# Rank-32 token mixing: the parts of t summed before they are split, one matmul per token tile

## The diff under test

U_st holds the high of U twice and then its low twice, so that PSUM's partitions 0 to 63 and 64 to 127 hold the two parts of t, each in two copies. ScalarE copies the lower half's partner across (`t1_shift`), VectorE sums the two (`t1_sum`), ScalarE makes the sum's high in partitions 0 to 63 (`t1_high`), VectorE its low in 64 to 127 (`t1_low`). V is one tile with high and low in alternate blocks of 32 partitions, and one matmul per token tile remains. In the second batch all six token tiles and their additions stand behind `group(0, 3)` and `group_low(0, 3)`, where three stood ahead of them; in the first batch VectorE's new `head` (the sum) stands ahead of attention's `group`.

```diff
--- before.py
+++ after.py
@@ -441,8 +441,8 @@
 
                 def split_U():
 
-                    highs = [U_st[:, :, 2 * i * RANK:(2 * i + 1) * RANK] for i in range(2)]
-                    lows = [U_st[:, :, (2 * i + 1) * RANK:(2 * i + 2) * RANK] for i in range(2)]
+                    highs = [U_st[:, :, i * RANK:(i + 1) * RANK] for i in range(2)]
+                    lows = [U_st[:, :, (2 + i) * RANK:(3 + i) * RANK] for i in range(2)]
                     for high in highs:
                         nc.gpsimd.tensor_copy(high, U_raw[:, :, :]).then_inc(U_split, 1)
                     for i in range(2):
@@ -452,11 +452,15 @@
 
                 def split_V():
 
-                    V_hi, V_lo = (q_lo[:, at, :].rearrange("r (t p) -> r t p", p=P) for at in (4, 5))
+                    V_st = q_lo[:, 4, :].rearrange("r (t p) -> r t p", p=P)
                     own = V_raw[:, :].rearrange("r (p t) -> r t p", t=NT)
-                    nc.gpsimd.tensor_copy(V_hi, own).then_inc(V_split, 1)
+                    nc.gpsimd.tensor_copy(V_st, own).then_inc(V_split, 1)
                     pool.wait_ge(V_split, 1)
-                    nc.gpsimd.tensor_tensor(V_lo, own, V_hi.bitcast(F32), ALU.subtract).then_inc(V_split, 1)
+                    for i in (1, 3):
+                        low = slice(i * RANK, (i + 1) * RANK)
+                        nc.gpsimd.tensor_tensor(V_st[low, :, :], own[low, :, :], V_st[low, :, :].bitcast(F32),
+                                                ALU.subtract).then_inc(V_split, 1)
+                        pool.wait_ge(V_split, 2 + i // 2)
 
                 for G in range(GPP):
                     if not (first_pair and G < 2):
@@ -672,16 +676,18 @@
                 for t in range(TPP):
                     if t + 2 < TPP or not last_pair:
                         rowmax(g, t + 2)
+                    if last_pair and t == TPP - 1:
+                        mix[0]()
                     if t % GT == GT - 1 and not (first_pair and t // GT == 0):
                         group(t // GT - 1)
                     if last_pair and t == TPP - 1:
-                        mix[0]()
+                        mix[1]()
                     low(t, 0)
                     low(t, 1)
                     if first_pair and t == 0:
                         first_link(LAST)
                 if last_pair:
-                    mix[1]()
+                    mix[2]()
                     group(GPP - 1)
 
             over_pairs(dve, body)
@@ -874,7 +880,7 @@
             x_area.append(sb(f"x_area{e}", [P, (2 * NT - 1) * DM]))
             w2_raw.append(sb(f"w2_raw{e}", [P, DM]))
         uT = sb("uT", [P, KD, S])
-        sb("wt1_area", [P, KD, S])
+        wt1_area = sb("wt1_area", [P, KD, S])
         sb("U_rows", [P, NT * RANK])
         for i in range(2):
             sb(f"a_area{i}", [P, BLOCKS, 2, P])
@@ -893,7 +899,8 @@
 
         tmp2, tmp1 = (h[:, e, :].rearrange("p (k c) -> p k c", k=2) for e in range(2))
         snap = V_raw[:, 0:GW]
-        V_hi, V_lo = (q_lo[:, at, :] for at in (4, 5))
+        V_st = q_lo[:, 4, :]
+        t_full = wt1_area[0:2 * RANK, 1, 0:DM]
         t1 = q_lo[:, 6:8, :].rearrange("p g s -> p (g s)")[:, 0:B * DM].rearrange("p (b c) -> p b c", b=B)
         t1_bank = acc[0][:, :]
         t2_hi, t2_lo = (a[:, 3:3 + NR, :] for a in (x_hi, x_lo))
@@ -906,6 +913,8 @@
                           for at in (4, 6))
 
         tok_mm = sem("tok_mm")
+        tok_shifted = sem("tok_shifted")
+        tok_summed = sem("tok_summed")
         wt_in = [sem(f"wt{i}_in") for i in (1, 2)]
         wt_hi_made = sem("wt_hi_made")
         wt1_made = sem("wt1_made")
@@ -1160,8 +1169,7 @@
                     pe.wait_ge(exp_done, NPAIR * TPP)
                 elif t == 4:
                     pe.wait_ge(p_lo, NPAIR * TPP * 2)
-                nc.tensor.matmul(mix_bank(m)[:, :], V_hi[:, cols], t1[:, b, :], start=True, stop=False)
-                nc.tensor.matmul(mix_bank(m)[:, :], V_lo[:, cols], t1[:, b, :], start=False, stop=True).then_inc(mix_mm, 1)
+                nc.tensor.matmul(mix_bank(m)[:, :], V_st[:, cols], t1[:, b, :], start=True, stop=True).then_inc(mix_mm, 1)
 
             def token_first(cc, t):
 
@@ -1296,10 +1304,8 @@
                 group(0, 1)
                 token_first_low(1)
                 group(0, 2)
-                for t in range(GT):
-                    token_second_low(1, t)
                 group(0, 3)
-                for t in range(GT, NT):
+                for t in range(NT):
                     token_second_low(1, t)
                 for g in range(len(GROUPS)):
                     group(1, g)
@@ -1426,12 +1432,18 @@
                 act.wait_ge(prod_done, BLOCKS * woven(n) + 1)
                 nc.scalar.activation(snap, up_bank(n, 0), ACT.Copy).then_inc(snap_done, 1)
 
+            def t1_shift(b):
+
+                act.wait_ge(tok_mm, b + 1)
+                nc.scalar.activation(t_full, t1_bank[2 * RANK:4 * RANK, :], ACT.Copy).then_inc(tok_shifted, 1)
+
             def t1_high(b):
-                act.wait_ge(tok_mm, b + 1)
-                nc.scalar.activation(t1[:, b, :], t1_bank, ACT.Copy).then_inc(tok_hi_made, 1)
+                act.wait_ge(tok_summed, b + 1)
+                nc.scalar.activation(t1[0:2 * RANK, b, :], t_full, ACT.Copy).then_inc(tok_hi_made, 1)
 
             def head():
                 a_high(0)
+                t1_shift(0)
                 t1_high(0)
 
             def tail():
@@ -1450,6 +1462,7 @@
                     block_high(t)
                 group_high(0, 1)
                 a_high(1)
+                t1_shift(1)
                 t1_high(1)
                 for t in range(GT, NT):
                     uT_copy(0, t)
@@ -1610,10 +1623,13 @@
 
             c11, c12, c21, c22 = (c_block(i, k) for i in range(2) for k in range(2))
 
+            def t1_sum(b):
+                dve.wait_ge(tok_shifted, b + 1)
+                nc.vector.tensor_tensor(t_full, t1_bank[0:2 * RANK, :], t_full, ALU.add).then_inc(tok_summed, 1)
+
             def t1_low(b):
                 dve.wait_ge(tok_hi_made, b + 1)
-                low = slice(2 * RANK, 4 * RANK)
-                nc.vector.tensor_tensor(t1[low, b, :], t1_bank[low, :], t1[low, b, :].bitcast(F32),
+                nc.vector.tensor_tensor(t1[2 * RANK:4 * RANK, b, :], t_full, t1[0:2 * RANK, b, :].bitcast(F32),
                                         ALU.subtract).then_inc(tok_made, 1)
 
             def first_sums():
@@ -1628,6 +1644,9 @@
                 t_block(tmp1, block_of(1, 0), tmp1)
 
             def head():
+                t1_sum(0)
+
+            def middle():
                 t1_low(0)
 
             def tail():
@@ -1648,13 +1667,12 @@
                 for t in range(GT, NT):
                     block_low(t)
                 group_low(0, 1)
+                t1_sum(1)
                 a_low(1, 0)
                 t1_low(1)
                 group_low(0, 2)
-                for t in range(GT):
-                    add_mix(1, t)
                 group_low(0, 3)
-                for t in range(GT, NT):
+                for t in range(NT):
                     add_mix(1, t)
                 w2_low(0)
                 group_low(1, 0)
@@ -1724,7 +1742,7 @@
                 for k in range(NT):
                     add_down(NCH - 1, k)
 
-            return head, tail, rest
+            return head, middle, tail, rest
 
         return sync, gpsimd, scalar, vector, tensor
 
@@ -1777,8 +1795,8 @@
 
             @block.vector
             def _(dve):
-                head, tail, rest = mix_part[3](dve)
-                heads_part[3](dve, (head, tail))
+                head, middle, tail, rest = mix_part[3](dve)
+                heads_part[3](dve, (head, middle, tail))
                 rest()
 
             @block.tensor
```

## The computation

```python
def _moe_ref(x, U, V, w_ch1, w_ch2):        # x: 2 x 768 x 512, U: 768 x 32, V: 32 x 768
    xt = x.transpose(0, 2, 1)
    h = xt @ U @ V
    u = x + h.transpose(0, 2, 1)
    ch = np.maximum(u @ w_ch1, 0.0) @ w_ch2
    return (u + ch).astype(np.float32)
```

## Where the time went without the edit

| | |
|---|---|
| time, median of 3 runs | 761.1 us (760.86 to 763.4) |
| profiled execution: time, span | 762.35 us, 759.9 us |
| TensorE matmul busy | 750.5 us, 99% |
| VectorE busy | 553.0 us, 73% |
| ScalarE busy | 387.0 us, 51% |
| GpSimd busy | 266.8 us, 35% |
| granted TensorE clock | 1.0 |
| chain that ended last | PE 94%, DVE 3%, the rest 1% each or less |

### Profiler output for the unedited kernel

One profiled execution on the slowest core, in us unless ns is written; L12 is line 12 of the kernel. 1 busy time (PEld: TensorE's weight loads), 2 busy tenths in 40 slices (PEclk: granted clock), 3 DMA queues, 4 the chain that ended last, 5 costly groups with the idle time before them and its releaser, 6 DMA issues.

```text
span 759.9 us, 12488 instructions
## 1 busy us (share of the span) xinstructions
PE 750.5 (99%) x4187; PEld 677.5 (89%) x4187; DVE 553.0 (73%) x865; ACT 387.0 (51%) x708; POOL 266.8 (35%) x280
## 2 busy tenths in 40 slices
PE   8989999999999999999999999999999999999998
PEld 8979999999999889888898889988988989889986
DVE  4788999999999777676677555556955556975554
ACT  4678888888888655343363222344440354423410
POOL 1351332233577522312565212234461244423000
PEclk9999999999999999999999999999999999999999
DMA  9824453444534013422111022111201111251002
GB/s 296 194 69 131 135 144 100 119 114 104 127 92 121 1 57 115 142 88 72 56 56 56 29 70 69 56 56 56 83 29 56 55 57 56 79 171 56 28 29 83
DMA packets 64043, 66.65 MB, mean 88 GB/s; under 512 B 6400, under 2 KB 53824, under 8 KB 64000
## 3 DMA queue, kind: packets, MB, share of 16 engines
q1 hardware_dynamic: 63856, 66.05, 30.5%
q10 hardware_dynamic: 144, 0.03, 0.0%
HBM read 42.27 MB, written 4.72 MB: 62 GB/s over the span
## 4 chain that ended last, share of the span: by engine, by line
PE 94%; DVE 3%; POOL 1%; ACT 1%; DMA 1%; issue 1%; SPq 0%; DVEq 0%; ACTq 0%
PE bank L1272 30%; PE bank L1250 25%; PE back L800 8%; PE back L814 4%; PE front L718 4%; PE back L816 4%; PE front L721 4%; PE bank L1176 2%; PE bank L1191 2%; PE bank L1222 2%; PE front L742 2%; PE back L825 1%; PE bank L1202 1%; PE back L778 1%; PE bank L1145 1%; DMA q_raw<-in_q_dram 1%
## 5 line engine op out<-in xcount | busy, mean ns | idle before, releaser
L1412 ACT ACTIVATE qT_hi<-h 128x768 fp32r<-128x768 f32 x52 | 44.0, 846 | 221.8 <-DVE h L1609 168.7
L1272 PE MATMUL bank<-w_hi,kT_hi 128*128 128x512 f32 x336 | 133.2, 396 | 0.0
L1272 PE MATMUL bank<-w_lo,qT_hi 128*128 128x512 f32 x336 | 132.6, 395 | 0.0
L1272 PE MATMUL bank<-w_hi,qT_hi 128*128 128x512 f32 x336 | 131.5, 391 | 0.1
L1250 PE MATMUL bank<-bc_lo,a_hi 128*128 128x384 f32 x364 | 122.5, 337 | 0.0
L1250 PE MATMUL bank<-bc_hi,a_hi 128*128 128x384 f32 x364 | 122.4, 336 | 0.0
L1250 PE MATMUL bank<-bc_hi,a_lo 128*128 128x384 f32 x364 | 121.8, 335 | 0.0
L1609 DVE TENSOR_TENSOR h<-bank,h 128x384 f32<-128x384 f32 x130 | 69.5, 551 | 53.5 <-PE bank L1250 53.5
L1084 POOL TENSOR_TENSOR a_raw<-a_raw 128x256 f32<-128x256 f32 x26 | 24.6, 945 | 235.6 <-DMA a_raw<-in_moe_w_ch_dram 235.6
L1597 DVE SCALAR_TENSOR_TENSOR kT_hi<-h,qT_hi 128x768 fp32r<-128x768 f32 x52 | 63.7, 1225 | 55.0 <-ACT qT_hi L1412 54.9
L656 DVE TENSOR_TENSOR pT_lo<-back,pT_hi 128x384 fp32r<-128x384 f32 x192 | 97.9, 551 | 5.4 <-ACT pT_hi L553 2.7
(11 more groups left out here) (172 smaller groups left out, 1406.4 us busy)
## 6 DMA issues: line engine op xcount, KB each, us to landing
a_raw<-in_moe_w_ch_dram SPq DMA_DIRECT2D x56, 256.0 KB, 3.1
w_raw<-in_moe_w_ch_dram SPq DMA_DIRECT2D x56, 256.0 KB, 2.7
Q<-qT_hi SPq DMA_DIRECT2D x64, 96.0 KB, 2.2
K<-kT_hi SPq DMA_DIRECT2D x64, 96.0 KB, 2.2
q_raw<-in_q_dram SPq DMA_DIRECT2D x8, 384.0 KB, 6.6
k_raw<-in_k_dram SPq DMA_DIRECT2D x8, 384.0 KB, 7.0
Q<-qT_lo SPq DMA_DIRECT2D x32, 96.0 KB, 2.1
K<-kT_lo SPq DMA_DIRECT2D x32, 96.0 KB, 2.1
```

The source lines that it names most:

```text
L1272: last = nc.tensor.matmul(acc[k][:, :], y[hs_at(n)][:, e, k * P:(k + 1) * P], w[n % 2][:, e, :], start=(start and i == 0), stop=(stop and ...
L1412: nc.scalar.activation(hs_hi[0][:, e, :], h[:, e, :], ACT.Relu).then_inc(hs_hi_made, 1)
```

## On the chip

Run time stayed within half a per cent, up by 0.22%.

The changed kernel takes 763.12 us (median of 12 runs, 761.94 to 764.58) against 761.17 us before (median of 12): ratio 1.0022, 95% interval 1.0015 to 1.003. It is slower by 1.95 us, where 761.9 us, 0.8 us more than the 761.1 us known then, was forecast. TensorE has 12 matmuls less (4,187 became 4,175) and 0.9 us less busy time (750.5 us became 749.6 us); the span of the profiled execution is 762.4 us.

What follows compares the result with a forecast made beforehand. The prediction took TensorE (99% busy) to bound the kernel, with VectorE setting the order where the change acts. Its terms, 0.4 - 1.4 + 1.8 = 0.8 us later than 761.1 us, gave 761.9 us, range 759.2 to 763.4.

Steps and rivals of the forecast that it cites:

- No gain from 12 matmuls less: Both batches: 12 matmuls fewer free 2.8 us of TensorE, half per batch; the first batch's 1.4 us become waiting.
- Second batch, group(0, 3) 1.4 us earlier but three additions of 0.6 us more ahead of the second weights' low, 0.4 us net: Second batch, path to down: group(0, 3) loses three token tiles ahead, -1.4 us; three more additions before w2_low, +1.8 us.
- First batch, 0.7 us for the sum less 0.34 us of idle time, some 0.4 us: First batch, VectorE before group(0, 0): the sum pushes everything 0.7 us back, idle 0.34 us absorbs half, start 0.4 us later.
- The shift stays to the end: After down starts: TensorE has hardly any slack, so the 0.8 us delay remains to the kernel's end.
- The rival that DMA traffic slowed TensorE: Second batch, behind the w2_low wait: DMA traffic, not idle time, lowers the clock; raised with the experiments, no chance given.
- its slower end: Both batches: added passes exposed, 1.3 us each, with three additions behind, 764.1 us; slower by over 0.5% given 0.03.

## Looking back

### Why the prediction was right in direction and short in size

**The main cause.** The change takes matmuls from TensorE where VectorE decides when it goes on. What was saved became a wait of 1.9 us for the low of the second weights, which stands on VectorE behind six additions, and behind this wait TensorE's granted clock fell from 1.00 to 0.50 (2.4 to 1.2 GHz) for over three microseconds: 1.57 us of the profiled execution's loss. With that low put ahead of the additions the kernel took 760.35 us; with the wait filled by ten matmuls whose result nothing reads, and the start behind it unchanged, 762.07 us, where the changed kernel took 763.12 us.

**No gain from 12 matmuls less: right.** The prediction took the 2.8 us of TensorE as lost to waiting, since VectorE sets the order. The traces bear it out: of the five stretches measured from 200 us to the last matmul none became shorter.

**Second batch, group(0, 3) 1.4 us earlier but three additions of 0.6 us more ahead of the second weights' low, 0.4 us net: right.** The stretch from the first product of the first batch with the first weights to the first product with the second weights grew from 17.68 to 18.06 us. With the order of the second batch alone changed in the kernel before, and no sum, it was 18.08 us.

**First batch, 0.7 us for the sum less 0.34 us of idle time, some 0.4 us: mis-sized.** The first products with the first weights (group(0, 0)) began 0.13 us later. Measured from the first matmul of the batch, VectorE came 0.60 us later to the small passes ahead of block_low, the low of the transposed blocks for which those products wait (9.53 us in place of 8.93), not 0.7, since the sum could begin 0.1 us before the copy that it was put ahead of. At block_low only 0.17 us of this was left (10.15 us in place of 9.98): the slack was 0.43 us, the 0.34 us of idle time and some 0.08 us by which block_low, once nothing holds it up, starts before the pass ahead of it has ended (265.87 against 265.95 us).

**"The shift stays to the end": the step that failed.** The prediction counted TensorE's wait as the time it lasts, saw in it only a place in which products could hide, and put what comes behind it at nothing. Where the clock held, that is so: in the five experiments the rest took 471.33 to 471.37 us, whatever the shift. In the changed kernel it is not. From the first product with the second weights to the last matmul the kernel needed 471.34 us before and 472.91 us after, with the same instructions in it. It is one wait that does this: a wait of the same 1.9 us in two pieces (1.14 and 0.76 us, with three products and three additions again ahead as before) left the clock at 1.00 in all 11 executions, a wait of 0.5 us likewise. The rival that DMA traffic slowed TensorE falls: with the wait filled, DMA was as busy (share 1.04) and the clock 1.00, and in the kernel before both stood together too (share 1.06, clock 1.00 from 286 to 287 us). The Trainium skill's page "TensorE: Matmul & The Clock Gate" has the rule in its part on the HAM clock gate: the chip gates TensorE's clock to half when the engine has been idle, and gives it back after activity. The trace agrees on the levels and their order: 0.50 behind the wait, 1.00 again from 291 us.

**The split of V on GpSimd, not counted at all.** The prediction does not mention that GpSimd makes V's low in two instructions in place of one. They took 4.55 us in place of 2.25 us, although each covers 32 partitions and not 128, and what stands behind them on GpSimd came 2.2 us later. So one of its later splits ran beside a small VectorE pass ahead of avT, which took 0.90 us in place of 0.16; TensorE waited 0.27 us for avT, and the stretch near 200 to 233 us grew by 0.47 us. That GpSimd held VectorE up is read from the ends of the two instructions (224.85 and 224.88 us, and as close where the cut was made alone); no run moved GpSimd's split away. The same cut made in the kernel before (two instructions of 64 partitions: 4.60 us) made that stretch 0.56 us longer. The Trainium skill's "GPSIMD Engine Reference", section "Instruction dispatch", says that every one of GpSimd's eight cores gets each instruction and serves its own 16 partitions; a slice of partitions then saves no time, and the trace agrees.

**The total.** The path costs 0.47 + 0.13 + 0.38 = 0.98 us; the executions whose clock hardly fell stand at 762.07 us, 0.90 us above the 761.17 us of before. The forecast of 0.8 us came near this sum by luck, with two terms that were wrong in opposite directions (0.4 us for the first batch, nothing for GpSimd). The range held 763.12 us by luck too: its slower end was argued from added passes exposed in both batches, 1.3 us each, and the trace shows 0.13 us in the first batch and no wait for them in the second. The rest of the 1.95 us is the clock: 1.05 us of the median went when the wait was filled. In single executions it mixes with the start: the profiled one stands 2.4 us above 762.07 us, of which its trace shows 1.57 us behind the wait, and near 200 us it was already 0.8 to 1.3 us later than the profiled executions of the experiments (199.75 us against 198.45 to 198.91). What stays open is why the clock hardly fell in five of 12 executions of the same kernel. And the changed kernel was not run again beside the experiments, whose kernel before took 761.47 and 761.32 us: a part of the clock's fall that hangs on the chip is not excluded, though the clock held in all 33 executions with the wait filled, split in two, or short (0.5 us).

### What to carry to other kernels

Work taken from the engine that bounds a kernel is a gain only where that engine itself ends the wait; look first at what releases its next instruction, and put that one ahead in its engine's list (here one moved line was worth 2.8 us, 763.12 against 760.35 us; against the kernel before it gave nothing clear of the noise, ratio 0.9992, interval 0.9983 to 1.0001). Where TensorE has to wait, one long wait can cost more than its length: split it or fill it, and read the granted clock behind it. On GpSimd count instructions by their elements per partition, not by their partitions, and look at what VectorE does while they run.

### What the runs showed of the hardware beside this

VectorE and GpSimd slowed each other where their float32 work in SBUF overlapped. In the kernel with the second weights' low put ahead, it ran beside GpSimd's sums of the first weights; in the timelines of GpSimd and VectorE:

```profile
280.95 1.09 POOL L1093 TENSOR_TENSOR a_raw<-a_raw 128x256 f32<-128x256 f32 x1 [13.13 <-DMA a_raw<-in_moe_w_ch_dram]
282.12 1.07 POOL L1095 TENSOR_TENSOR a_raw<-a_raw 128x256 f32<-128x256 f32 x1
283.15 0.73 POOL L1096 TENSOR_TENSOR a_raw<-a_raw 128x256 f32<-128x256 f32 x1
```

```profile
280.75 1.84 DVE L1605 TENSOR_TENSOR w_lo<-w_raw,w_hi 128x512 fp32r<-128x512 f32 x2
282.51 3.67 DVE L1550 TENSOR_TENSOR x<-bank,x 128x512 f32<-128x512 f32 x6
```

The two lows took 1.84 us, against 1.28 us in the kernel before, where GpSimd had just ended its sums, and GpSimd's sums 1.09 and 1.07 us in place of 0.73 us. The additions, which read one operand from PSUM, ran beside the third sum at their usual pace (3.67 us for six) and left it at 0.73 us. In the kernel before with V's low cut in two, where one sum alone overlapped, the first low took 1.03 us of the chain in place of 0.61, and the products with the second weights began 18.10 us after group(0, 0) in place of 17.68.
